# Attention opening: mark writes moved between engines, TensorE's matmuls of zeros left out

**Profiler page.** One profiled execution on the slowest core, in us unless ns is written; L12 is line 12 of the kernel. 1 busy time (PEld: TensorE's weight loads), 2 busy tenths in 40 slices (PEclk: granted clock), 3 DMA queues, 4 the chain that ended last, 5 costly groups with the idle time before them and its releaser, 6 DMA issues.

```text
span 621.5 us, 10327 instructions
## 1 busy us (share of the span) xinstructions
PE 613.6 (99%) x3361; PEld 537.0 (86%) x3361; DVE 453.4 (73%) x849; ACT 393.5 (63%) x730; POOL 206.3 (33%) x189
## 2 busy tenths in 40 slices
PE   9899999999999999999999999999999999999997
PEld 6799999999999987888888888888888888888886
DVE  7999989999899868975575555676666576746562
ACT  7689898989898857654454444565555355445452
POOL 8459789797886620000000000000000132323330
PEclk9999999999999999999999999999999999999999
DMA  7676878767786422320000000011210023231321
GB/s 190 165 180 159 207 203 200 187 159 192 203 196 155 95 67 69 119 69 18 0 1 0 1 1 2 18 51 51 52 53 17 1 68 103 61 93 51 84 69 52
DMA packets 48549, 56.83 MB, mean 91 GB/s; under 512 B 29897, under 2 KB 33153, under 8 KB 48513
## 3 DMA queue, kind: packets, MB, share of 16 engines
q1 hardware_dynamic: 48224, 56.32, 35.2%
q10 hardware_dynamic: 288, 0.06, 0.0%
HBM read 25.29 MB, written 3.19 MB: 46 GB/s over the span
## 4 chain that ended last, share of the span: by engine, by line
PE 97%; DVE 1%; issue 0%; ACT 0%; POOL 0%; ACTq 0%; POOLq 0%
PE pv_out L1046 11%; PE out L1465 11%; PE h L393 11%; PE scores L988 10%; PE probs_t L1020 10%; PE acc L1272 7%; PE acc L1273 7%; PE acc L1274 7%; PE h L374 7%; PE h L375 7%; PE h L376 7%; PE probs_t L956 1%; PE probs_t L1056 1%; PE probs_t L957 1%; DVE pt_lo L865 1%
## 5 line engine op out<-in xcount | busy, mean ns | idle before, releaser
L865 DVE TENSOR_TENSOR pt_lo<-probs_t,pt_hi 128x512 fp32r<-128x512 f32 x144 | 94.1, 681 | 18.8 <-ACT pt_hi L737 18.5
L1317 POOL TENSOR_TENSOR st<-st 128x1 f32<-128x1 f32 x12 | 10.0, 831 | 284.7 <-DVE st L1412 284.7
L1149 ACT ACTIVATE u_sb<-h 128x512 f32<-128x512 f32 x48 | 28.7, 598 | 112.4 <-PE h L376 112.4
L737 ACT ACTIVATE pt_hi<-probs_t 128x512 fp32r<-128x512 f32 x144 | 80.0, 593 | 22.2 <-PE probs_t L1020 22.2
L717 ACT ACTIVATE probs<-held,nmax 128x768 f32<-128x768 f32 x96 | 90.0, 938 | 3.4 <-DVE held L859 2.8
L859 DVE TENSOR_SCALAR_CACHE_REDUCE held<-scores 128x768 f32<-128x768 f32 x96 | 90.6, 945 | 1.4 <-PE scores L988 1.4
L1046 PE MATMUL pv_out<-pt_hi,v_hl 128*128 128x256 f32 x288 | 75.3, 296 | 0.0
L1020 PE MATMUL probs_t<-id_sb,probs 128*128 128x128 f32 x576 | 71.3, 273 | 2.3 <-DVE bits L822 2.2
L1046 PE MATMUL pv_out<-pt_lo,v_hl 128*128 128x256 f32 x288 | 71.4, 282 | 0.0
L1020 PEld LDWEIGHTS probs_t<-id_sb,probs 128*128 128x128 f32 x576 | 65.6, 141 | 5.1 <-DVE bits L822 2.5
L1227 DVE TENSOR_SCALAR u_sb<-u_sb 128x512 f32<-128x512 f32 x48 | 20.5, 426 | 66.5 <-ACT u_sb L1149 66.4
(11 more groups left out here) (143 smaller groups left out, 1501.5 us busy)
## 6 DMA issues: line engine op xcount, KB each, us to landing
w_raw<-in_w SPq DMA_DIRECT2D x16, 512.0 KB, 4.3
qk_raw<-in_qk_t SPq DMA_DIRECT2D x15, 384.0 KB, 5.0
q_hh<-qk_hi SPq DMA_DIRECT2D x30, 192.0 KB, 4.5
w_raw<-in_w SPq DMA_DIRECT2D x16, 256.0 KB, 2.6
v_raw<-in_v SPq DMA_DIRECT2D x16, 192.0 KB, 3.2
moved<-pv_sb SPq DMA_DIRECT2D x16, 192.0 KB, 3.9
inv_all<-inv_rows SPq DMA_DIRECT2D x16, 192.0 KB, 4.4
out<-osb SPq DMA_DIRECT2D x12, 256.0 KB, 2.0
```

The lines of the kernel that those rows point to most:

```text
L737: nc.scalar.activation(blocks(pt_hi, jj, g), bankful(g), ACT.Copy).then_inc(s_ph[g], 1)
L865: nc.vector.tensor_tensor(blocks(pt_lo, jj, g), bankful(g), blocks(pt_hi, jj, g), ALU.subtract).then_inc(s_pl[g], 1)
```

**Timings so far.**

- time, median of 3 runs: 623.85 us (623.53 to 625.03)
- the profiled execution's own time: 623.93 us
- its span: 621.5 us
- PE busy in the span: 613.6 us (99%)
- DVE, ACT, POOL busy: 453.4, 393.5, 206.3 us
- PE's share of the chain that ended last: 97%
- PE busy from 20 to 24 us: 1.79 of 4.00 us
- granted TensorE clock from 0 to 2 us and in every later stretch of the first 40 us: 1.00

**Computes.**

```
q_bits = (q @ proj > 0); k_bits = (k @ proj > 0)        # q, k, v: 2 x 8 heads x 768 x 64; proj: 64 x 6
mask   = bucket(q_bits)[:, None] == bucket(k_bits)[None, :]
scores = where(mask, q @ k.T / 8, -1e9)
attn   = softmax(scores);  x = attn @ v                  # -> 1536 x 512
h = x @ w_in;  x = (h * tanh(softplus(h))) @ w_out       # 512 -> 2048 -> 512
h = x @ w_in2; x = norm(h * softmax(h)) @ w_out2         # 512 -> 1024 -> 512
```

**Change tried.**

- The three groups of matmuls of zeros (11, 7, 3) and the memset of their operand are gone.
- The low part of q's first half in `q_lm` is copied by GpSimd, no longer by VectorE. The first mark rows of `k_hm` are written by VectorE, no longer by GpSimd. The mark rows of `q_lm` of head 0's second half are written by ScalarE.
- Of head 1, all three mark writes (`marks`, and the two halves of `q_lm`) go from VectorE to ScalarE.
- `minus_lo`, the negated lower sums, lies in `marks`, no longer in `bits`, and so waits for the transfers of `marks`.
- The first bit sums take high and low part of one half before the other half. TensorE waits for the low parts of the next head ahead of the second pair's transposes, no longer at the bit sums.

```diff
--- before.py
+++ after.py
@@ -102,7 +102,6 @@
         c_first = sem("hash_consts_loaded")
         c_id = sem("identity_loaded")
         c_g = sem("norm_gain_loaded")
-        c_warm = sem("pool_warm_zeroed")
         c_zero = sem("pool_consts_set")
         c_rows = sem("dve_mark_rows_zeroed")
         c_rows_k = sem("pool_mark_rows_zeroed")
@@ -120,7 +119,7 @@
         s_lo = sem("qk_lo_ready")
         s_first = sem("pool_first_parts")
         s_first_a = sem("act_first_parts")
-        s_mk1 = sem("dve_second_query_marks")
+        s_mk1 = sem("act_second_query_marks")
         s_dh = [sem("qk_hi_placed_0"), sem("qk_hi_placed_1")]
         s_dh0 = [sem("first_q_hi_placed_0"), sem("first_q_hi_placed_1")]
         s_dl = [sem("qk_lo_placed_0"), sem("qk_lo_placed_1")]
@@ -171,7 +170,7 @@
             p_low = sb(att, "p_low", [P, DH + P], F32R)
             p_up = sb(att, "p_up", [P, DH + 2 * P], F32R)
             p_up_halves = p_up[:, DH:].rearrange("p (a n) -> p a n", a=2)
-            minus_lo = bits[DH:DH + BITROWS]
+            minus_lo = marks[DH:DH + BITROWS].bitcast(F32)
             q_hh = sb(att, "q_hh", [P, 2, SEQ], F32R)
             q_lm = sb(att, "q_lm", [P, 2, SEQ], F32R)
             k_hl = sb(att, "k_hl", [P, 2, SEQ], F32R)
@@ -561,13 +560,11 @@
 
             @block.gpsimd
             def _(pool):
-                nc.gpsimd.memset(x_f32[:, 0:2 * P], 0.0).then_inc(c_warm, 1)
                 nc.gpsimd.memset(two_sb[:], 2.0).then_inc(c_zero, 1)
                 nc.gpsimd.memset(p_both[:].bitcast(F32), 0.0).then_inc(c_zero, 1)
                 nc.gpsimd.memset(p_low[:].bitcast(F32), 0.0).then_inc(c_zero, 1)
                 nc.gpsimd.memset(p_up[:].bitcast(F32), 0.0).then_inc(c_zero, 1)
                 nc.gpsimd.memset(rowsum[:], 1e-9).then_inc(c_zero, 1)
-                pool.wait_ge(c_warm, 1)
                 pool.wait_ge(c_zero, 5)
                 nc.gpsimd.memset(k_hm[DH:P].bitcast(F32), 0.0).then_inc(c_rows_k, 1)
                 pool.wait_ge(c_rows_k, 1)
@@ -593,7 +590,6 @@
                     pool.wait_ge(ldq[s], LOAD * (head + s))
                     if isinstance(i, int) and i == 2:
                         pool.wait_ge(s_first_a, 6)
-                        pool.wait_ge(s_mk0, 1)
                         for half in range(2):
                             pool.wait_ge(s_dh0[half], LOAD)
                     if i >= 2:
@@ -669,12 +665,10 @@
                 pool.wait_ge(s_hi0, 1)
                 pool.wait_ge(s_hi, 1)
                 nc.gpsimd.tensor_copy(k_hm[0:DH, 0], qk_hi[DH:P, 0]).then_inc(s_first, 1)
-                pool.wait_ge(s_first, 1)
-                pool.wait_ge(s_bit, 1)
-                pool.wait_ge(c_first, 16)
-                from_, f, addend = mark_rows(32, 0)
-                nc.gpsimd.tensor_scalar(marks_at(k_hm, 0, 0), from_, f, addend, ALU.mult, ALU.add).then_inc(s_first, 1)
+                pool.wait_ge(s_lo0, 1)
+                nc.gpsimd.tensor_copy(q_lm[0:DH, 0, 0:HALF], qk_lo[0:DH, 0, 0:HALF]).then_inc(s_first, 1)
                 pool.wait_ge(s_first, 2)
+                pool.wait_ge(s_first_a, 3)
                 split_qk(1, 1, 0)
                 split_v(0, 0, 0)
 
@@ -727,8 +721,7 @@
                     upto(s_bit, act, i)
                     if isinstance(i, int) and i == 2:
 
-                        act.wait_ge(s_mk1, 2)
-                        act.wait_ge(s_mk, 1)
+                        act.wait_ge(s_md, MARKED - UNMARKED)
                     nc.scalar.activation(minus_lo, bit_bank()[DH:DH + BITROWS], ACT.Copy,
                                          scale=-1.0).then_inc(s_neg, 1)
 
@@ -745,6 +738,20 @@
                         upto(s_add, act, i - 1)
                     nc.scalar.activation(pv_sb[:, h, 2 * P * k:2 * P * (k + 1)], po[:, :],
                                          ACT.Copy).then_inc(s_pe, 1)
+
+                def query_marks(i, half, done):
+
+                    act.wait_ge(s_bit, i + 1)
+                    from_, f, addend = mark_rows(0, half)
+                    nc.scalar.activation(marks_at(q_lm, i, half), from_, ACT.Identity, bias=addend,
+                                         scale=f).then_inc(done, 1)
+
+                def second_marks():
+
+                    act.wait_ge(s_bit, 2)
+                    rows = slice(0, FIRST_ROWS)
+                    nc.scalar.activation(marks[rows], bits[rows], ACT.Identity, bias=factor[3][rows],
+                                         scale=factor[2][rows]).then_inc(s_mk, 1)
 
                 act.wait_ge(c_sign, 4)
                 halves_of = [slice(0, HALF), slice(HALF, SEQ)]
@@ -768,6 +775,8 @@
                                      scale=f).then_inc(s_first_a, 1)
                 nc.scalar.activation(q_hh[0:DH, 0, HALF:SEQ], qk_hi[0:DH, 0, HALF:SEQ], ACT.Copy).then_inc(s_first_a, 1)
                 nc.scalar.activation(q_lm[0:DH, 0, HALF:SEQ], qk_lo[0:DH, 0, HALF:SEQ], ACT.Copy).then_inc(s_first_a, 1)
+                act.wait_ge(c_rows, 1)
+                query_marks(0, 1, s_first_a)
                 exp(0, 0)
                 exp(0, 1)
 
@@ -785,6 +794,11 @@
                             if p == 1:
                                 lower_sums(i + 2)
                             exp(t, jj + 3)
+                            if first and p == 0:
+                                second_marks()
+                                query_marks(1, 0, s_mk1)
+                            if first and p == 1:
+                                query_marks(1, 1, s_mk1)
                             pv_out(pair_of(t, jj) - 1, i if p else i - 1, h if p else 1 - h, (p - 1) % GROUPS)
                 attention_loop(act, body)
 
@@ -818,7 +832,7 @@
 
                     upto(s_mk, dve, i - 1)
                     if isinstance(i, int) and i == 2:
-                        dve.wait_ge(s_mk1, 2)
+                        dve.wait_ge(s_mk1, 1)
                     nc.vector.tensor_tensor(bits[0:BITROWS], bit_bank()[0:BITROWS], minus_lo,
                                             ALU.is_gt).then_inc(s_bit, 1)
 
@@ -826,29 +840,18 @@
 
                     dve.wait_ge(s_bits, i + 1)
                     if i == 1:
-                        dve.wait_ge(s_mk0, 3)
-                        dve.wait_ge(s_first, 2)
-                        dve.wait_ge(s_first_a, 4)
+                        dve.wait_ge(s_mk0, 2)
+                        dve.wait_ge(s_first_a, 7)
                     nc.vector.tensor_scalar(bits[0:FIRST_ROWS], first_bits[0:FIRST_ROWS], 0.0, None,
                                             ALU.is_gt).then_inc(s_bit, 1)
 
-                def query_marks(i, half):
-
-                    dve.wait_ge(s_bit, i + 1)
-                    from_, f, addend = mark_rows(0, half)
-                    nc.vector.tensor_scalar(marks_at(q_lm, i, half), from_, f, addend, ALU.mult,
-                                            ALU.add).then_inc(s_mk1 if i else s_mk0, 1)
-
                 def mark(i):
                     if not exists(i, NHEAD):
                         return
                     dve.wait_ge(s_bit, i + 1)
-                    second = isinstance(i, int) and i == 1
-                    if not second:
-                        upto(s_md, dve, MARKED * (i - 1) - UNMARKED)
-                    rows = slice(0, FIRST_ROWS if second else BITROWS)
-                    nc.vector.tensor_scalar(marks[rows], bits[rows], factor[2][rows], factor[3][rows], ALU.mult,
-                                            ALU.add).then_inc(s_mk, 1)
+                    upto(s_md, dve, MARKED * (i - 1) - UNMARKED)
+                    nc.vector.tensor_scalar(marks[0:BITROWS], bits[0:BITROWS], factor[2][0:BITROWS],
+                                            factor[3][0:BITROWS], ALU.mult, ALU.add).then_inc(s_mk, 1)
 
                 def row_max(n, j):
 
@@ -875,15 +878,17 @@
                     dve.wait_ge(s_den, i + 1)
                     nc.vector.reciprocal(inv[:, h], inv[:, h]).then_inc(s_inv, 1)
 
-
-                dve.wait_ge(s_lo0, 1)
-                nc.vector.tensor_copy(q_lm[0:DH, 0, 0:HALF], qk_lo[0:DH, 0, 0:HALF]).then_inc(s_mk0, 1)
                 dve.wait_ge(c_rows, 1)
                 dve.wait_ge(c_first, 16)
                 dve.wait_ge(c_both, 3)
                 first_bit(0)
-                for half in range(2):
-                    query_marks(0, half)
+
+                dve.wait_ge(s_bit, 1)
+                dve.wait_ge(c_rows_k, 1)
+                for tile, row in ((k_hm, 32), (q_lm, 0)):
+                    from_, f, addend = mark_rows(row, 0)
+                    nc.vector.tensor_scalar(marks_at(tile, 0, 0), from_, f, addend, ALU.mult,
+                                            ALU.add).then_inc(s_mk0, 1)
                 row_max(0, 0)
                 row_max(1, 1)
                 row_max(2, 0)
@@ -900,18 +905,13 @@
                             probs_lo(t, jj, 0)
                             if start:
                                 first_bit(1)
```

(35 more changed lines are left out.)

**After the run.** Change in run time: +0.55%.

The changed kernel took 627.90 us (median of 10 runs, 626.29 to 630.85), the kernel before in the same series 624.92 us (623.53 to 625.66). The ratio is 1.0055, with a 95% interval of 1.0039 to 1.0072: about 3 us slower. The profiled execution took 627.92 us, with a span of 626.1 us.

A forecast was written before the change was run, and what follows sets the result against it. TensorE was taken to bound the kernel (97% of its chain of waits). Up to 2.8 us regained less 1.1 us for slow clock and new wait gave 1.7 us net: 622.2 us, 8 times in 10 between 620.9 and 624.0 us.

The forecast's parts named there:

- the new wait costs 0 to 0.3 us: Opening, ahead of the transposes: TensorE's new wait for the third head's low parts was to cost 0 to 0.3 us.
- The gain from the mark writes: Opening: moving VectorE's second-head mark writes to ScalarE was to give back up to 2.8 us of TensorE's idle time.
- two idle stretches: TensorE idle 0.56 us before the second head's first scores and 2.21 us before the transposes at 23.82 us.
- The clock: Opening: without the zeros, TensorE's rise from 1.2 to 2.4 GHz was expected near 9 to 11 us.
- Slow passes: Opening at 1.2 GHz: first scores 0.6 to 0.7 us late; next tile 0.6 us more in half the cases.
- The strongest way to the other side: Gaps between scores keep the clock low until about 16 us; 3 us more lost, end at 625.2 us; no own chance.

**Why the prediction was wrong.**

The forecast was 622.2 us, a gain of 1.7 us, and the kernel came out 3 us slower, at 627.9 us. The main cause is one wait. The change lets TensorE wait for the next head's low parts of q and k ahead of the second pair's transposes, which don't need them, and no longer at the bit sums, which do. With this wait alone put back at the bit sums, the changed kernel took 622.2 us: 5.7 us less, and 0.44% below the kernel before. With this wait alone moved ahead of the transposes in the kernel before, that took 629.2 us and not 624.2 us.

**The step that failed: "the new wait costs 0 to 0.3 us".** It was priced once, at its first place in the opening. There it cost nothing: GpSimd's low parts were ready at 15.99 us and the transposes came at 18.60 us. But the line stands in the loop over the heads. In the trace with the wait put back, GpSimd ends its split of head 7's operands at 86.12 us, 0.92 us after the transposes of head 5 begin and 1.10 us before the bit sums of head 7. In this head the old place had 1.1 us to spare, and the new one was 0.9 us too early. With the wait just behind the transposes, 1.23 us later than in the change, the kernel took 621.8 us. TensorE did not pass the wait: in the changed kernel the same split ended at 85.05 + 1.84 = 86.89 us, and the transposes, which don't read it, began at 87.02 us. The Trainium skill, page "PSUM — Partial Sum Buffer", section "Engine vs sequencer instructions", says that "MATMULs start and complete in program order". The trace agrees: the bit sums, behind these transposes in the program, began at 89.09 us. The rows that price the move were in the trace of the kernel before too (timeline: start us, us, then engine, line and tiles):

```profile
79.88 2.23 POOL L634 TENSOR_TENSOR x_f<-x_f,inv_all 128x768 f32<-128x768 f32 x1
...
84.09 1.84 POOL L608 TENSOR_TENSOR qk_lo<-qk_raw,qk_hi 128x768 fp32r<-128x768 f32 x1
...
85.11 1.47 PE L1020 MATMUL probs_t<-id_sb,probs 128*128 128x128 f32 x12
...
87.13 0.43 PE L956 MATMUL probs_t<-qk_hi,p_both 128*128 128x384 f32 x1
```

There the same split ended at 84.09 + 1.84 = 85.93 us, 0.82 us after the transposes began. Of the six stops on GpSimd's low parts that the changed kernel's trace lists between 24 and 250 us, five came in every second head like this one, where GpSimd first scales the outputs of a finished pair of heads (the row of 2.23 us).

**Why it did not cost once and then cease.** A late GpSimd would be caught up with if its work did not depend on TensorE. It does: GpSimd adds the two halves of a finished product with v after a transfer, and only then splits the next operands. In the changed kernel its split for head 7 started at 85.05 us, 0.96 us later than in the kernel before. So each stop would push out the result that the next wait asks for, and TensorE fell from 0.19 us ahead at the bit sums of head 3 to 4.90 us behind at those of head 15. This loop is argued from the order of the program and from the chain that ended last, where TensorE's share fell from 97% to 79% and transfers, their issue and GpSimd came in; no run cut it.

**Listed idle time was smaller than the loss.** The six listed stops sum to 3.3 us of idle time, and TensorE lost 5.1 us. At one stop with 0.20 us of listed idle time the transposes started at 45.70 us, 0.53 us after the last score pass (45.17 us), where with the wait put back the distance is 0.17 us (45.26 and 45.43 us). The end of such a pass is shown about 0.33 us after its start, though the next starts after 0.17 us, so a stop costs some 0.2 us more than its idle time, and shorter stops are not listed at all: before the transposes of 113.70 us the distance was 0.40 us, with no idle time listed.

**The gain from the mark writes was right in kind, and larger.** The forecast was at most 2.8 us for two idle stretches that ended on VectorE's mark writes. With wait and zeros as before, and only the mark writes and copies moved and the first bit sums reordered, the kernel took 620.3 us, 3.9 us less (interval 2.9 to 5.4 us from the ratio). The trace of that kernel has 3.3 us of it at the bit sums of head 3. The same undercount is in the 2.8 us: across the two stretches TensorE's starts lay 0.90 and 2.55 us apart in the kernel before (19.08 and 19.98, 21.27 and 23.82 us), 3.1 us more than two distances of 0.17 us. Which of the moved writes brought how much was not run apart.

**The clock was the right mechanism, and probably priced too low.** Slow passes were put at about 0.9 us, with the rise to 2.4 GHz near 9 to 11 us. Putting the zeros back into the changed kernel gave 1.6 us, and 1.9 us with the wait also put back; the kernel before without its zeros lost 1.4 us, with an interval of 0.6 to 1.9 us that still holds the 0.9. The rise came at different times in different executions: between 15 and 16 us in that of the changed kernel, between 12 and 13 us in the run with the wait just behind the transposes, at about 8 us in the kernel before with only its zeros left out. The Trainium skill says on the page "TensorE: Matmul & The Clock Gate", section "Part 1: The HAM clock gate (the "warmup" mystery)", that the number of slow matmuls at the start varies from run to run of one kernel; these three traces agree in kind, though they are of three kernels, one execution each. The same section puts this price at under 1% of a typical span; the 1.4 to 1.9 us here are 0.2 to 0.3%.

**The strongest way to the other side was the wrong one.** It named a clock that stays low until 16 us, with 3 us more lost and an end at 625.2 us. In the profiled execution the clock did stay low that long, and it cost some 3.1 us in the opening: the transposes that end it came at 23.53 us, and at 20.41 us in the profiled execution with zeros and wait put back. But the mark writes gave 3.4 us there, so the opening still ended 0.29 us ahead of the kernel before. The rival that was needed, a wait met again in each head, was not among those given.

**That 622.2 us came out with the wait put back is in part luck.** It is the forecast to the tenth, but the gain was 3.9 us and not at most 2.8, and the missing zeros cost 1.9 us and not about 0.9. The two errors are of one size and cancel.

**What to carry to other kernels.**

The wait here stopped all that stood behind it on TensorE, so such a wait belongs as near as possible to its first reader; moving it behind 12 transposes was worth some 6 us. Price a moved wait wherever the loop meets it, by three rows of a middle iteration: when the producer ends, when the engine reaches the old place, and when it reaches the new one. Where a change has several parts, run their combinations: here one wait and the missing zeros hid a gain of 0.66% in the moved writes.

**What the runs showed that was not expected.**

- The granted clock of a page can read 1.00 while TensorE runs at 1.2 GHz. The changed kernel's windows from 4 to 16 us print 1.00, with passes of 384 columns 0.32 us apart up to 15 us. In the opening the distance between matmul starts is the measure.
- One idle stretch of 2.19 us in the kernel before without zeros was followed by a granted clock of 0.50, at the cost of 1.6 us; the idle stretch of 2.21 us in the kernel before was not, in its profiled execution. But the kernel before seems to have it in other executions: of its 34 executions in two series, 12 had a mean granted clock of 0.996 or 0.997 (the profiled execution with the fall has 0.997) and a median of 625.3 us, and 22 had 0.999 or 1.000 and a median of 623.8 us. With mark writes moved and the zeros in, no such idle stretch is left in the trace and no execution of 14 was below 0.999. So a part of the 3.9 us may be this fall avoided; the 12 executions have no trace, and it is not shown. The waits of up to 0.9 us in the loop were not followed by a lower granted clock in any profiled execution.
- Without the zeros the changed kernel's times spread more: 626.29 to 630.85 us, against 625.11 to 627.68 us with them. The different times of the clock's rise would fit this, but it is no rule here: the kernel before spread over 3.5 us with its zeros (623.22 to 626.68) and over 2.2 us without them (623.86 to 626.08).
